# ln tiles of a second MLP turned by a 16-bit transfer, in place of TensorE transposes

## What was changed

The transposes on TensorE and their PSUM tile go away. GpSimd copies cen, seen as 16-bit words, into two planes: the one halves of all values, then the other halves. One DMA transpose issued by SyncE turns the planes, 128 x 2048 16-bit words (512 KB), from SBUF to SBUF. VectorE interleaves the turned halves into lnT, in SBUF, of which ScalarE and VectorE then make lnT_hi and lnT_lo. The new buffers lie in SBUF that the first MLP's last weights leave. h2 gets banks 2-3 as a third buffer, TensorE makes the output product of tile s - 3 in step s, and the row statistics get four buffers. GpSimd waits for the first MLP to end before its first split.

```diff
@@ -94,6 +95,14 @@
         win_raw = sb(raw, "win_raw", [P, F1 * WC], F32)
         wout_raw = sb(raw, "wout_raw", [P, F1 * WC], F32)
         raw.close()
+        late = ExitStack()
+        sb(late, "late_tiles", [P, F1 * WC], F32R)
+        planes = sb(late, "planes", [P, 2, 2, FF2], U16)
+        turned_planes = sb(late, "turned_planes", [P, 2, 2 * F2, P], U16)
+        lnT = sb(late, "lnT", [P, 2, FF2], F32)
+        late.close()
         win_lo = sb(ctx, "win_lo", [P, F1 * WC], F32R)
         wout_lo = sb(ctx, "wout_lo", [P, F1 * WC], F32R)
...
@@ -147,7 +156,7 @@
         solu = sb(mlp2, "solu", [P, 2, FF2], F32)
         cen = sb(mlp2, "cen", [P, 2, FF2], F32)
         lnT_lo = sb(mlp2, "lnT_lo", [P, 2, FF2], F32R)
-        stat = sb(mlp2, "stat", [P, 2, 16], F32)
+        stat = sb(mlp2, "stat", [P, 4, 16], F32)
         mlp2.close()
         bank = ctx.enter_context(nc.psum_tensor("bank", [P, 8, 512], F32))
...
@@ -230,10 +241,8 @@
             return bank[:, 2 + d, 0:CH]
         def h2_bank(i):
-            first = 0 if i % 2 == 0 else 6
+            first = (0, 6, 2)[i % 3]
             return bank[:, first:first + 2, :].rearrange("p b c -> p (b c)")
-        lnT_bank = bank[:, 2:4, :].rearrange("p b c -> p (b c)")
         def x_cols(u):
             at = (u % PPB) * CH + (u // PPB % HPC) * UQ
...
@@ -350,6 +359,14 @@
                     sp.dma_start(y[:, i % 2, :].bitcast(F32).rearrange("p (k s) -> p k s", k=KD),
                                  src[:, :, (i % TPC) * P:(i % TPC + 1) * P]).then_inc(y_in[i % 2], 16)
+            def turn(i):
+                if i >= 2:
+                    sp.wait_ge(joined_ok, i - 1)
+                sp.wait_ge(split_ok, i + 1)
+                sp.dma_start(turned_planes[:, i % 2, :, :], planes[:, i % 2, :, :].rearrange("p h c -> p (h c)"),
+                             transpose=True).then_inc(turned_in[i % 2], 16)
             def store(i):
                 sp.wait_ge(o_ok, i + 1)
                 sp.dma_start(out[i * P:(i + 1) * P, :], o_sb[:, i % 2, :]).then_inc(o_out[i % 2], 16)
...
@@ -363,12 +380,14 @@
                 load_w2(g)
             for d in range(KD):
                 sp.wait_ge(y_saved[d], 64)
-            for i in range(TT + 2):
+            for i in range(TT + 3):
                 if i + 2 < (NCHUNK - 2) * TPC:
                     sp.wait_ge(h2_ok, i + 1)
                     load_y(i + 2)
-                if i >= 2:
-                    store(i - 2)
+                if i < TT:
+                    turn(i)
+                if i >= 3:
+                    store(i - 3)
             for i in range(2):
                 sp.wait_ge(o_out[i], 16 * (TT // 2))
...
@@ -424,11 +443,18 @@
                         windows_k(u)
             pool.wait_ge(half_ok, 1)
+            pool.wait_ge(down_ok, STEPS)
             for i in range(TT):
                 if i >= 2:
-                    pool.wait_ge(o_ok, i - 1)
+                    pool.wait_ge(turned_in[i % 2], 16 * (i // 2))
+                pool.wait_ge(cen_ok, i + 1)
+                nc.gpsimd.tensor_copy(planes[:, i % 2, :, :],
+                                      cen[:, i % 2, :].bitcast(U16).rearrange("p (c h) -> p h c", h=2))\
+                  .then_inc(split_ok, 1)
+                if i >= 4:
+                    pool.wait_ge(o_ok, i - 3)
                 pool.wait_ge(vare_ok, i + 1)
-                nc.gpsimd.tensor_tensor(stat[:, i % 2, 8:9], stat[:, i % 2, 7:8], minus_half[:, :], ALU.pow)\
+                nc.gpsimd.tensor_tensor(stat[:, i % 4, 8:9], stat[:, i % 4, 7:8], minus_half[:, :], ALU.pow)\
                   .then_inc(rstd_ok, 1)
         @block.scalar
...
@@ -559,32 +585,34 @@
             w2_high(F1 - 2)
             w2_high(F1 - 1)
-            for s in range(TT + 2):
-                p = s % 2
+            for s in range(TT + 3):
+                p, w = s % 2, s % 4
                 if s < TT:
                     act.wait_ge(m2_ok, s + 1)
                     if s >= 2:
                         act.wait_ge(solu_ok, s - 1)
-                    nc.scalar.activation(e_sb[:, p, :], h2_bank(s), ACT.Exp, bias=stat[:, p, 0:1],
-                                         accum_out=stat[:, p, 1:2]).then_inc(e2_ok, 1)
+                    nc.scalar.activation(e_sb[:, p, :], h2_bank(s), ACT.Exp, bias=stat[:, w, 0:1],
+                                         accum_out=stat[:, w, 1:2]).then_inc(e2_ok, 1)
                 if s == 0:
                     chunk_y(NCHUNK - 1)
+                if s < TT:
+                    act.wait_ge(cen_ok, s + 1)
+                    nc.scalar.activation(solu[:, p, :], cen[:, p, :], ACT.Square, accum_out=stat[:, w, 6:7])\
+                      .then_inc(var_ok, 1)
                 if 1 <= s <= TT:
-                    act.wait_ge(lnT_ps, s)
+                    if s == 1:
+                        act.wait_ge(down_ok, STEPS)
+                    act.wait_ge(joined_ok, s)
                     if s >= 3:
                         act.wait_ge(o_ps, s - 2)
-                    nc.scalar.copy(lnT_hi[:, 1 - p, :], lnT_bank).then_inc(lnhi_ok, 1)
-                if s < TT:
-                    act.wait_ge(cen_ok, s + 1)
-                    nc.scalar.activation(solu[:, p, :], cen[:, p, :], ACT.Square, accum_out=stat[:, p, 6:7])\
-                      .then_inc(var_ok, 1)
-                if s >= 2:
-                    act.wait_ge(rstd_ok, s - 1)
-                    act.wait_ge(o_ps, s - 1)
-                    if s >= 4:
-                        act.wait_ge(o_out[p], 16 * (s // 2 - 1))
-                    nc.scalar.activation(o_sb[:, p, :], bank[:, 4 + p, :], ACT.Copy, scale=stat[:, p, 8:9])\
-                      .then_inc(o_ok, 1)
+                    nc.scalar.copy(lnT_hi[:, 1 - p, :], lnT[:, 1 - p, :]).then_inc(lnhi_ok, 1)
+                if s >= 3:
+                    act.wait_ge(rstd_ok, s - 2)
+                    act.wait_ge(o_ps, s - 2)
+                    if s >= 5:
+                        act.wait_ge(o_out[1 - p], 16 * ((s - 3) // 2))
+                    nc.scalar.activation(o_sb[:, 1 - p, :], bank[:, 5 - p, :], ACT.Copy,
+                                         scale=stat[:, (s - 3) % 4, 8:9]).then_inc(o_ok, 1)
         @block.vector
         def _(dve):
...
@@ -768,39 +796,47 @@
             w2_scaled(F1 - 1)
             w2_low(F1 - 1)
-            for s in range(TT + 2):
-                p = s % 2
+            for s in range(TT + 1):
+                p, w = s % 2, s % 4
                 if s < TT:
+                    if s >= 4:
+                        dve.wait_ge(o_ok, s - 3)
                     dve.wait_ge(h2_ok, s + 1)
-                    nc.vector.tensor_reduce(stat[:, p, 0:1], h2_bank(s), AX.X, ALU.max, negate=True).then_inc(m2_ok, 1)
+                    nc.vector.tensor_reduce(stat[:, w, 0:1], h2_bank(s), AX.X, ALU.max, negate=True).then_inc(m2_ok, 1)
                     dve.wait_ge(e2_ok, s + 1)
-                    nc.vector.tensor_scalar_add(stat[:, p, 2:3], stat[:, p, 1:2], EPS_SUM).then_inc(d2_ok, 1)
+                    nc.vector.tensor_scalar_add(stat[:, w, 2:3], stat[:, w, 1:2], EPS_SUM).then_inc(d2_ok, 1)
                     dve.wait_ge(d2_ok, s + 1)
-                    nc.vector.reciprocal(stat[:, p, 3:4], stat[:, p, 2:3]).then_inc(r2_ok, 1)
+                    nc.vector.reciprocal(stat[:, w, 3:4], stat[:, w, 2:3]).then_inc(r2_ok, 1)
                     dve.wait_ge(r2_ok, s + 1)
                     if s >= 2:
                         dve.wait_ge(var_ok, s - 1)
-                    nc.vector.scalar_tensor_tensor(solu[:, p, :], h2_bank(s), stat[:, p, 3:4], e_sb[:, p, :],
-                                                   ALU.mult, ALU.mult, accum_out=stat[:, p, 4:5]).then_inc(solu_ok, 1)
+                    nc.vector.scalar_tensor_tensor(solu[:, p, :], h2_bank(s), stat[:, w, 3:4], e_sb[:, p, :],
+                                                   ALU.mult, ALU.mult, accum_out=stat[:, w, 4:5]).then_inc(solu_ok, 1)
                     dve.wait_ge(solu_ok, s + 1)
-                    nc.vector.tensor_scalar_mul(stat[:, p, 5:6], stat[:, p, 4:5], 1.0 / FF2).then_inc(mean_ok, 1)
+                    nc.vector.tensor_scalar_mul(stat[:, w, 5:6], stat[:, w, 4:5], 1.0 / FF2).then_inc(mean_ok, 1)
                     if s >= 2:
-                        dve.wait_ge(lnT_ps, s - 1)
+                        dve.wait_ge(split_ok, s - 1)
                     dve.wait_ge(mean_ok, s + 1)
-                    nc.vector.tensor_scalar(cen[:, p, :], solu[:, p, :], stat[:, p, 5:6], None, ALU.subtract)\
+                    nc.vector.tensor_scalar(cen[:, p, :], solu[:, p, :], stat[:, w, 5:6], None, ALU.subtract)\
                       .then_inc(cen_ok, 1)
                 if s == 0:
                     chunk_y(NCHUNK - 1)
-                if 1 <= s <= TT:
+                if s >= 1:
+                    if s >= 3:
+                        dve.wait_ge(lnlo_ok, s - 2)
+                    dve.wait_ge(turned_in[1 - p], 16 * ((s - 1) // 2 + 1))
```

(52 more changed lines are left out.)

## The program it belongs to

```python
def _moe_ref(x, w_in, w_out):
    h = np.maximum(x @ w_in, 0.0)
    return (h * h @ w_out).astype(np.float32)

def _moe2_ref(x, w_in, w_out, g_ln):
    h = x @ w_in
    h_max = np.max(h, axis=-1, keepdims=True)
    e = np.exp(h - h_max)
    sm = e / (np.sum(e, axis=-1, keepdims=True) + 1e-09)
    solu = h * sm
    mu = np.mean(solu, axis=-1, keepdims=True)
    var = np.mean((solu - mu) ** 2, axis=-1, keepdims=True)
    ln = (solu - mu) / np.sqrt(var + 1e-06) * g_ln
    return (ln @ w_out).astype(np.float32)
```

## Where the time went without the edit

| | us |
|---|---|
| median of 3 runs | 483.61 (483.56 to 484.01) |
| the profiled execution's own time | 483.07 |
| its span | 481.3 |
| TensorE busy | 474.0 (98%) |
| VectorE busy | 253.7 (53%) |
| ScalarE busy | 207.4 (43%) |
| GpSimd busy | 30.9 (6%) |

### Its profile

How to read it: one execution, slowest core, us unless ns; L and a number is a source line. 1 busy time by engine, 2 the same in 40 slices (tenths; PEclk the granted TensorE clock), 3 DMA queues, 4 the chain that set the end, 5 groups by cost and what they waited for, 6 DMA issues and landing times.

```text
span 481.3 us, 7844 instructions
## 1 busy us (share of the span) xinstructions
PE 474.0 (98%) x2990; PEld 436.1 (91%) x2990; DVE 253.7 (53%) x517; ACT 207.4 (43%) x525; POOL 30.9 (6%) x60
## 2 busy tenths in 40 slices
PE   7999999999999999999999999999999999999997
PEld 5799999899999999999999999999888888888885
DVE  5888787985443444634443424456574444444450
ACT  3986666544343343533433423334353333333341
POOL 2321000240000000000000000000000000000000
PEclk9999999999999999999999999999999999999999
DMA  8999532223211110411000412121122000000001
GB/s 304 290 351 354 153 97 80 87 73 127 70 31 31 57 30 29 161 33 55 1 1 1 133 44 89 44 89 44 56 76 67 24 31 30 26 23 22 23 22 45
DMA packets 27494, 39.73 MB, mean 83 GB/s; under 512 B 2592, under 2 KB 16832, under 8 KB 27456
## 3 DMA queue, kind: packets, MB, share of 16 engines
q1 hardware_dynamic: 27456, 39.22, 25.2%
HBM read 32.77 MB, written 6.29 MB: 81 GB/s over the span
## 4 chain that ended last, share of the span: by engine, by line
PE 86%; issue 7%; DVE 2%; DMA 2%; SPq 1%; ACT 1%; POOL 0%; POOLq 0%; ACTq 0%; DVEq 0%
PE bank L903 25%; PE bank L931 25%; PE bank L1053 13%; PE bank L1026 12%; PE bank L825 4%; PE bank L880 3%; PE bank L1041 2%; PE bank L850 2%; DMA win_raw<-w_in_t 2%; PE bank L859 1%; DVE solu L783 1%; DVE stat L775 1%; DVE lnT_lo L796 0%; SPq L250 0%; PE bank L831 0%
## 5 line engine op out<-in xcount | busy, mean ns | idle before, releaser
L903 PE MATMUL bank<-x_hi,win_hi 128*128 128x384 f32 x256 | 87.7, 343 | 0.0
L931 PE MATMUL bank<-h_hi,wout_hi 128*128 128x384 f32 x256 | 85.9, 335 | 0.0
L903 PE MATMUL bank<-x_hi,win_lo 128*128 128x384 f32 x256 | 85.7, 335 | 0.0
L931 PE MATMUL bank<-h_hi,wout_lo 128*128 128x384 f32 x256 | 85.6, 334 | 0.0
L903 PE MATMUL bank<-x_lo,win_hi 128*128 128x384 f32 x256 | 85.6, 334 | 0.0
L931 PE MATMUL bank<-h_lo,wout_hi 128*128 128x384 f32 x256 | 85.5, 334 | 0.0
L650 DVE TENSOR_TENSOR sqr<-relu 128x384 f32<-128x384 f32 x64 | 35.7, 558 | 88.2 <-ACT relu L490 87.9
L490 ACT ACTIVATE relu<-bank 128x384 f32<-128x384 f32 x64 | 31.5, 492 | 108.5 <-PE bank L903 108.3
L903 PEld LDWEIGHTS bank<-x_hi,win_hi 128*128 128x128 f32 x256 | 48.1, 188 | 0.5 <-DMA q_sb<-qT 0.3
L903 PEld LDWEIGHTS bank<-x_lo,win_hi 128*128 128x128 f32 x256 | 48.1, 188 | 0.0
L931 PEld LDWEIGHTS bank<-h_lo,wout_hi 128*128 128x128 f32 x256 | 48.1, 188 | 0.0
(11 more groups left out here) (78 smaller groups left out, 705.2 us busy)
## 6 DMA issues: line engine op xcount, KB each, us to landing
q_sb<-qT SPq DMA_DIRECT2D x24, 192.0 KB, 2.8
win_raw<-w_in_t SPq DMA_DIRECT2D x8, 512.0 KB, 11.8
wout_raw<-w_out_t SPq DMA_DIRECT2D x8, 512.0 KB, 12.7
win_raw<-w_t SPq DMA_DIRECT2D x8, 512.0 KB, 3.3
v_ext<-vwin SPq DMA_DIRECT2D x24, 144.0 KB, 2.9
k_raw<-kT SPq DMA_DIRECT2D x8, 400.0 KB, 4.2
out<-o_sb SPq DMA_DIRECT2D x12, 256.0 KB, 2.0
v_first<-vrows SPq DMA_DIRECT2D x4, 384.0 KB, 8.3
```

Source lines behind the costliest of these rows:

```text
L903: last = nc.tensor.matmul(up_bank(n), win[a][:, f * WC + k * P:f * WC + (k + 1) * P], x[b][:, c % 2, k * CH:(k + 1) * CH], start=(k == 0 a ...
L931: last = nc.tensor.matmul(down_bank(d), wout[a][:, f * WC + d * P:f * WC + (d + 1) * P], h[b][:, n % 3, :], start=(f == 0 and a == 0 and b ...
```

## Measured

The kernel now needs 1.5% less time.

The changed kernel takes 476.52 us (median of 4, 474.92 to 478.41) against 483.81 us of before (483.56 to 484.19): a ratio of 0.985, 95% interval 0.9819 to 0.9881. Two later comparisons, each beside runs of the kernel before on the same chip, gave 475.09 against 484.03 us (0.9816, 0.9796 to 0.9837) and 474.32 against 483.43 us (0.9822, 0.9796 to 0.9847). So 7.3 to 9.1 us are gained, of 8.0 forecast.

The account below looks back on a forecast made before the run. TensorE was taken to bound the second MLP: 10.8 us of transposes saved less 2.8 us of idle at the end, net 8.0 us gained, gives 475.6 us, 8 times in 10 between 472.5 and 488.

Parts of the forecast that it names:

- the forecast 10.8 us: TensorE, second MLP: twelve groups of transposes, on the path throughout, are taken away, about 12 x 0.9 = 10.8 us.
- 2.8 us of idle time at the end: TensorE, ahead of the last output product: idles some 2.5 to 3 us, where before it idled 0.2.
- Hidden in mid-stage: Between first and last tiles: 10.9 us a tile; split and transfer together may take some 12 us before stretching the period.
- VectorE's row of work: VectorE, with its waits on ScalarE: grows from some 7.5 to 9.7 us a tile, still under 10.9.
- The open end: Last h2 to last product: cen, split, transfer, join, rounding, subtraction, about 19 us; three output products cover 16.4 us.
- The transfer itself: DMA transpose of 512 KB: 5.4 us as a floor from a plain load, taken as 7 us for 16-bit turning.
- The danger of a slow transfer: Turning takes 14 us a tile, not 7: loop about 13 us against 11.8, end 7 us worse, about 497 us.
- The smaller danger: GpSimd and VectorE slow each other in 16-bit strided copies, which would cost a few us.

## Looking back

### Why the prediction was right

The forecast was 475.6 us, and 476.52, 475.09 and 474.32 us were measured. The main cause of the gain is that TensorE was the limit of the whole second MLP (it waited 0.2 us there) and its twelve groups of transposes, 0.87 to 1.07 us each, are gone. With the transposes gone and nothing in TensorE's way (the last tile's split moved to VectorE), the stage from the first h2 product to the end takes 138.1 us against 149.7 before. The 11.6 us are the forecast 10.8 us (10.9 by the trace) and some 0.7 us because products run 5.44 us in place of 5.46 to 5.49 and the old wait is gone.

The forecast net gain was 10.8 us of transposes less 2.8 us of idle time at the end. In the first trace of the changed kernel the stage is 7.8 us shorter: 10.9 of transposes and 0.7 of faster products, less 1.85 of idle time and 1.9 by which the last product is slow. So the two terms of the forecast were each right in kind, the one at the end was 0.8 to 0.9 us too large, and two that it left out (0.7 and 1.9 us) partly cancel. That the sum came out within 1.3 us of all three medians is in part luck.

- Hidden in mid-stage: right. TensorE's pace is 10.88 us a tile, no idle time between the first and the last product. Leaving the transfers out altogether made no tile shorter. With the transfer of every tile but the last made twice, split and transfers took 11.4 us together, and the loop through split, transfers, join and the next cen but one took 10.3 us a tile, still under 10.88. By these rows the loop would stretch the period from some 12.5 us of split and transfer on (an estimate: 11.4 + 2 x 10.88 - 20.6), where the prediction put "some 12".
- VectorE's row of work was put at 7.5 us a tile before and 9.7 after. The traces show 6.7 (435.95 to 442.62 in the kernel before) and 9.3 (433.50 to 442.81 in the changed one). The conclusion, under 10.9, holds.
- The open end: right in kind and nearly in size, by terms that made up for each other. The chain from the last h2 to the last product was put at 19 us and measured 18.15, so the idle came to 1.85 us and not to 2.5 to 3. The split took 2.9 us, not 2; the transfer 5.8, not 7; the join 1.35, not 2.2. With the last transfer made twice, the idle grew to 6.0 us and the time to 480.49 us.
- The transfer itself was misjudged. The prediction took 5.4 us as a floor, scaled up from a plain load, and 7 us because turning should cost more. It took 4.3 us in mid-stage, under that floor. Only the last one took 5.8 to 5.9 us, in every trace of the changed kernel, and there a packet of instructions ran in its time. At 4.3 us the idle would have been some 0.4 us (an estimate: 1.85 less 1.5), so a delay that the prediction did not know brought its idle time near the forecast.
- Not in the forecast: the clock. In 7 of 13 executions the granted clock of TensorE fell to half for about 3 us behind that idle, and the last product took 7.3 in place of 5.7 us. These 1.6 us stand against the idle that was put too high, and in the first measurement, 0.9 us above the forecast, all four executions had the fall, in the later two, below it, 3 of 9. With matmuls put in the idle time the fall came in none of 10 executions.
- The danger of a slow transfer did not come about: 4.3 us, where the estimate above leaves it 9.6 beside a split of 2.9. Its loop of 13 us a tile for a transfer of 14 us fits the loop measured with doubled transfers. But its 497 us do not follow from its own terms: 12 tiles at 1.2 us more and 7 us at the end make some 505 us.
- The smaller danger, that the two engines slow each other, did come: GpSimd's split took 2.88 us beside VectorE's join and 1.89 where it did not meet it, and VectorE's subtraction 1.65 beside GpSimd in place of 1.23. That cost nothing in mid-stage and about 1 us at the end.
- The third h2 buffer, with the output product made one step later, is part of the gain though nothing in mid-stage needs it. With the transfer but without these two the kernel took 484.75 us against 484.03 before: the first output product then waits 3.9 us for a turned tile, the last two wait 5.7 us, and the clock falls. The two were not taken away singly.

The lowest median belongs to the kernel that makes the last tile's split on VectorE: 472.57 us, with no idle of TensorE. Turning the last tile by TensorE gives 473.41 us, which the intervals do not set apart from it.

What stays open: executions spread by 3 to 4 us even at full clock, up to 2.6 us of it ahead of the second MLP; what decides whether an idle of 2 us brings the clock down; and that an instruction fetch delays the last transfer by 1.5 us was seen to coincide, not tested.

### What to carry to other kernels

Work taken off the engine that is the limit is gained in full only while every later step stays hidden. The chain of the last tile has nothing behind it to hide it, so count the terms of that chain against the work left, and treat the last tile on its own (another engine, or the old way), as here for 1.1 to 2.2 us of the stage, and 1.6 more in executions whose clock would have fallen. A longer latency needs one more step of lead to fill and empty the row of steps, even if the steady pace never touches it. Idle of 2 us on TensorE cost up to 1.9 us more in the product behind it. A median that lands on the forecast does not show that each term was right: compare the chain term by term.

### What the runs showed of the hardware

- The transposing transfer of 512 KB of 16-bit values within SBUF took 4.3 us from issue to landing in steady state, moving 207 to 216 GB/s while it flowed; a plain load of 400 KB took 4.2 us. Of 155 such transfers in twelve traces, the 135 that met no packet of instructions took 4.23 to 4.40 us. All above 4.5 us (4.55 to 6.02) met one of 16 KB.
- A VectorE copy of 128 x 2048 16-bit values with a stride of two took 1.23 us when it splits and 1.35 us when it joins; GpSimd's took 1.89 us where it met no join. Beside VectorE's 1.34 us join it took 2.88 us, and its power of one column took 0.55 us alone, 1.52 beside a subtraction, and 2.40 where a join followed the subtraction: about as if the instruction that begins second stood still until the first is done. The Trainium skill, on the page GPSIMD Engine Reference, section "8. Key points", says that GpSimd shares its SBUF interfaces with VectorE and is in contention with instructions in a two-port mode or with two SBUF inputs. The trace agrees: the subtraction with two SBUF inputs and the power beside it took 1.71 and 1.52 us, apart 1.23 and 0.55 us.
- After 1.85 to 2.0 us without a matmul the granted clock fell in some executions and in others not, with the same program. With idles of 3.9 and 4.1 us (two h2 buffers) all 12 executions had the lower mean clock, with one of 3.1 us (transfers of tiles 0 to 10 made twice) all 8, and with 6.0 us all 6. With 1.1 us and a filler behind it none of 5 had it.
